# Lead-in of a recurrence-plus-experts kernel: span constants from index fills, routing constants moved ahead, and extra TensorE products

## The chip, the cores and the metric

The kernel runs on one core of one Trainium2 chip. A core has TensorE (PE, matrix products into PSUM), VectorE (DVE), ScalarE (ACT), GpSimd (POOL) and SyncE (SP, which here only issues DMAs). Each engine works through its own instruction stream and waits for the others by semaphores. The metric is the device time of one execution in microseconds.

## The reference

Three stages follow one another. The first is a recurrence with a complex, decaying state, the second a mixture of experts whose tokens are assigned greedily by score, the third a gated product.

```python
# a: B, H, S, D = 4, 8, 768, 48
mag = np.sqrt(a_re * a_re + a_im * a_im)
scale = np.minimum(mag, 0.999) / (mag + 1e-06)
a_re_n, a_im_n = (a_re * scale, a_im * scale)
for t in range(S):
    ar, ai = (a_re_n[:, :, t, :, None], a_im_n[:, :, t, :, None])
    new_re = ar * S_re - ai * S_im
    new_im = ar * S_im + ai * S_re
    kv = np.einsum('bhd,bhe->bhde', k[:, :, t], v[:, :, t])
    S_re, S_im = (new_re + kv, new_im)
    y[:, :, t] = np.einsum('bhd,bhde->bhe', q[:, :, t], S_re)
# x: y as 3072 tokens of 384
logits = x @ w_gate                  # 8 experts, 384 tokens each, assigned greedily
h = np.maximum(x[mask] @ w1[e], 0.0)
out[mask] = h @ w2[e]
a = x @ w_a
b = x @ w_b
y = (a * b @ w_out).astype(np.float32)
```

## The kernel before

The recurrence is computed in 24 tiles of 128 time steps (`G = 24`, six for each batch entry). A factor of the state is written as magnitude and phase, so that a product over a stretch of time becomes a sum of logarithms and a sum of angles, and these sums are matrix products with constant triangular matrices. Magnitudes and angles are made for two tiles at a time (a pair, `m`), everything else tile by tile (`g`, with buffer `u` = 0 or 1).

All order is written out by hand: each engine has a `start`, a loop `body` of which two run per pass of a hardware loop, and a `finish`. A body works on three tiles at once (`pre`, `mid`, `late`). The change touches only `start`, the lead-in, on TensorE, VectorE and GpSimd.

For the first tile the lead-in goes as follows. ScalarE and VectorE make `mag2`, `log_mag`, `log_twice` and `log_r`, the logarithms of the decays, from `a_re` and `a_im`. TensorE sums `log_r` to block middles with the constant `to_mid` (`sum_mids`) and to chunk ends with `mid_to_end` (`sum_ends`); ScalarE takes exponentials of these as `dec` and `to_end` (`decays`). TensorE also sums `log_r` over spans of several lengths with the constant `spans` (`sum_spans`, twice, for two halves of the heads), and ScalarE makes `span_dec` of these (`span_decays`). In parallel `den`, its inverse `den_inv`, the ratio and its arctangent `arc` (`denominator`, `inverse`, `invert`, `ratio`, `arctan`) give the angle `theta` (`angle`). TensorE sums `theta` over time (`sum_phase`: three products, of which two f32 ones are two instructions each in the trace); VectorE takes whole turns off (`turns`, `phase`, in `reduce_phase`), and ScalarE makes sines and cosines (`half_sines`). The sums of the second tile of a pair need the reduced phase of the first. GpSimd multiplies queries and keys by `dec` (`decay_qk`, into `qk_dec`) and by the sines (`rotate_first`, into `rot`), and keys by `to_end` (`kxt`). Then TensorE turns queries and keys (`turn`, L856) and the products with masked blocks (`gram_near`, `gram8` and so on) begin.

`spans` is a matrix of 128 x 66 zeros and ones. Column by column it says which time steps belong to a span. GpSimd makes it in `other_constants` with one memset and two selects for each group of columns, each select waiting for the one before (`step`). GpSimd also makes the constants of the routing, which is done some 400 us later (`constants_of_route`); in the kernel before they stand behind the first decays. A semaphore, `const_made`, counts four groups of constants: TensorE waits for the third before the first span sums, VectorE waits for the third before its first mask and for the fourth before its first choice of experts.

## Time and profile before

| | us |
|---|---|
| median of 3 runs | 1131.27 |
| lowest, highest | 1130.80, 1132.38 |
| the profiled execution, its own time | 1131.56 |
| its span in the trace | 1129.8 |

| engine | busy us | share of the span |
|---|---|---|
| PE, products | 1063.9 | 94% |
| PE, weight loads | 977.6 | 87% |
| DVE | 811.5 | 72% |
| ACT | 507.1 | 45% |
| POOL | 449.6 | 40% |

A timeline row gives the start, the duration, the engine, the line, the operation, what it writes and reads, and how many instructions were merged; in brackets stands how long the engine was idle before it and what ended that. Ends of products are modelled, so rows of TensorE that follow one another overlap a little; the distance from start to start is the better measure there. In a row of windows PEclk is the granted clock of TensorE as a share of 2.4 GHz. The experts and the third stage fill the span from about 440 us on; the recurrence takes the first 395 us.

### The profile page before, as it was taken

How to read it: one execution, taken by the hardware profiler on the slowest of the kernel's cores; microseconds unless marked ns; L12 is line 12 of the kernel's file. 1: busy time of each engine (PE TensorE's matmuls, PEld its weight loads, DVE VectorE, ACT ScalarE, POOL GpSimd, SP SyncE). 2: the span in 40 equal slices, each digit the busy share in tenths (PEclk: the TensorE clock that was granted, in tenths of full speed). 3: DMA queues.
4: the chain of work that ended last, by engine and by line, in shares of the span. 5: the costliest groups of instructions: out<-in, count | busy, mean ns of one | idle time of the engine just before them, and what ended most of it. 6: DMA issues, size and time to landing. Idle time of an engine off the chain costs nothing.

```text
span 1129.8 us, 36406 instructions
## 1 busy us (share of the span) xinstructions
PE 1063.9 (94%) x14126; PEld 977.6 (87%) x14126; DVE 811.5 (72%) x1812; ACT 507.1 (45%) x953; POOL 449.6 (40%) x473
## 2 busy tenths in 40 slices
PE   2899999999999927999999999999999999999998
PEld 1588888888888816899999999999999999999998
DVE  6779999999998877865865865865864864874222
ACT  7757777777776332224314323323323313323422
POOL 7556565655666326713303403403403502502501
PEclk9989999999999958999999999999999999999999
DMA  6333344444433154030030030030030030030000
GB/s 133 62 73 80 83 91 91 91 91 91 89 85 85 33 175 133 29 122 13 21 118 16 21 112 22 21 112 22 21 112 22 19 114 22 14 119 21 15 8 21
DMA packets 163640, 73.99 MB, mean 65 GB/s; under 512 B 140016, under 2 KB 158192, under 8 KB 163568
## 3 DMA queue, kind: packets, MB, share of 16 engines
q1 hardware_dynamic: 160496, 63.73, 21.5%
q0 software_dynamic: 3072, 9.44, 2.6%
q8 instruction: 28, 0.46, 0.2%
q14 instruction: 44, 0.36, 0.1%
HBM read 63.71 MB, written 9.44 MB: 65 GB/s over the span
## 4 chain that ended last, share of the span: by engine, by line
PE 58%; DVE 4%; issue 1%; DMA 1%; POOL 0%; ACT 0%; DVEq 0%; ACTq 0%; POOLq 0%; SPq 0%
PE tb L2217 27%; PE acc L1839 7%; PE acc L1841 7%; PE acc L1840 7%; PE tb L1839 2%; PE tb L1841 2%; PE tb L1840 2%; DVE slot L152 1%; PE ps_r L1749 1%; PE tb L1822 0%; DVE thr L145 0%; PE tb L2170 0%; PE tb L2174 0%; PE tb L2171 0%; DMA w2s<-in_moe_w 0%
## 5 line engine op out<-in xcount | busy, mean ns | idle before, releaser
L2028 ACT CAST ab_high<-ab 128x384 fp32r<-128x384 f32 x95 | 49.0, 516 | 224.0 <-DVE ab L2113 224.0
L1888 POOL TENSOR_TENSOR w_low<-w1s,w_high 128x384 fp32r<-128x384 f32 x64 | 65.7, 1035 | 144.1 <-ACT w_high L1967 144.1
L2113 DVE TENSOR_TENSOR ab<-tb,a_sb 128x384 f32<-128x384 f32 x95 | 52.9, 556 | 96.9 <-PE tb L2217 91.5
L1812 POOL DMA_INDIRECT xg<-x_rows,tok_next x24 | 25.7, 1072 | 219.9 <-issue 219.9
L2217 PE MATMUL tb<-x_high,wb_high 128*128 128x384 f32 x288 | 99.6, 346 | 0.0
L1839 PE MATMUL acc<-wo_high,ab_high 128*128 128x384 f32 x288 | 98.2, 341 | 0.1
L2217 PE MATMUL tb<-x_high,wa_high 128*128 128x384 f32 x288 | 97.5, 338 | 0.0
L1841 PE MATMUL acc<-wo_high,ab_low 128*128 128x384 f32 x288 | 97.3, 338 | 0.0
L1840 PE MATMUL acc<-wo_low,ab_high 128*128 128x384 f32 x288 | 97.1, 337 | 0.0
L2217 PE MATMUL tb<-x_high,wb_low 128*128 128x384 f32 x288 | 96.6, 336 | 0.0
L2116 DVE TENSOR_TENSOR ab_low<-ab,ab_high 128x384 fp32r<-128x384 f32 x95 | 53.6, 564 | 59.7 <-ACT ab_high L2028 59.7
L2217 PE MATMUL tb<-x_high,wa_low 128*128 128x384 f32 x288 | 96.4, 335 | 0.0
L2018 ACT COPY a_sb<-tb 128x384 f32<-128x384 f32 x96 | 46.1, 481 | 110.1 <-PE tb L2217 104.3
L1162 DVE TENSOR_TENSOR x<-ps_t,span_dec 112x512 f32<-112x512 f32 x144 | 90.0, 680 | 0.0
L152 DVE TENSOR_TENSOR slot<-best,thr 128x768 bf16<-128x768 f32 (+1 forms) x80 | 88.3, 1122 | 0.9
L1894 POOL TENSOR_TENSOR w_low<-w2s,w_high 128x384 fp32r<-128x384 f32 x64 | 73.1, 1142 | 37.5 <-ACT w_high L1978 37.2
L557 POOL TENSOR_TENSOR kxt<-rot,to_end 128x384 f32<-128x384 f32 x48 | 48.3, 1027 | 98.0 <-DVE log_r L1226 50.4
L2044 DVE SCALAR_TENSOR_TENSOR hid_low<-tb,hid_high 128x384 fp32r<-128x384 f32 x64 | 35.5, 555 | 58.5 <-ACT hid_high L2004 57.5
L524 POOL TENSOR_TENSOR qk_dec<-qk,dec 128x384 f32<-128x384 f32 x48 | 59.2, 1234 | 23.5 <-ACT dec L632 23.1
L1839 PE MATMUL acc<-hid_high,w_high 128*128 128x384 f32 x192 | 66.9, 349 | 1.5 <-DVE hid_low L2044 1.5
L2217 PE MATMUL tb<-x_low,wa_high 128*128 128x384 f32 x288 | 65.5, 335 | 0.0
L2217 PE MATMUL tb<-x_low,wb_high 128*128 128x384 f32 x288 | 65.4, 334 | 0.0
(375 smaller groups left out, 3018.6 us busy)
## 6 DMA issues: line engine op xcount, KB each, us to landing
w1s<-in_moe_w SPq DMA_DIRECT2D x8, 1536.0 KB
w2s<-in_moe_w SPq DMA_DIRECT2D x8, 1152.0 KB, 9.4
a_re_in<-in_a_re SPq DMA_DIRECT2D x30, 192.0 KB, 3.1
a_im_in<-in_a_im SPq DMA_DIRECT2D x30, 192.0 KB, 3.7
qk<-in_q SPq DMA_DIRECT2D x24, 192.0 KB, 2.7
qk<-in_k SPq DMA_DIRECT2D x24, 192.0 KB, 3.4
vv<-in_v SPq DMA_DIRECT2D x48, 96.0 KB, 2.8
x_rows<-ysb SPq DMA_DIRECT2D x24, 192.0 KB, 3.0
```

The lines of the kernel that those rows point to most:

```text
L152: return v.tensor_tensor(t["slot"][:, cols, :], scores[:, cols].unsqueeze(2).broadcast_to([P, n, NTH]), t["thr"][:, min(i, 1), :].unsqueez ...
L524: nc.gpsimd.tensor_tensor(qk_dec[:, :, cs], qk[:, u, :, cs], dec[:, :, cs], ALU.mult).then_inc(s["qk_decayed"], 1)
L1162: nc.vector.tensor_tensor(view(xw[n][:, hs, :]), mixed, by, ALU.mult).then_inc(s[f"scaled{w}"], 1)
L1839: nc.tensor.matmul(out_ap, left[0], right[0], start=start, stop=False)
L1840: nc.tensor.matmul(out_ap, left[0], right[1], start=False, stop=False)
L1841: return nc.tensor.matmul(out_ap, left[1], right[0], start=False, stop=stop)
L1888: nc.gpsimd.tensor_tensor(w1p[1][:, f % NW1, :, :], w1_tile(f), w1p[0][:, f % NW1, :, :].bitcast(F32), ALU.subtract).then_inc(s["w1_low"], 1)
L1894: nc.gpsimd.tensor_tensor(w2p[1][:, f % 2, :], w2s[:, f, :], w2p[0][:, f % 2, :].bitcast(F32), ALU.subtract).then_inc(s["w2_low"], 1)
L2028: nc.scalar.copy(abp[0][:, f % 2, :], ab[:, f % 2, :]).then_inc(s["ab_high"], 1)
L2113: nc.vector.tensor_tensor(ab[:, f % 2, :], tb[(2 * f + 1) % 4][:, 0:CAP], a_sb[:, f % 2, :], ALU.mult).then_inc(s["ab_made"], 1)
L2116: nc.vector.tensor_tensor(abp[1][:, f % 2, :], ab[:, f % 2, :], abp[0][:, f % 2, :].bitcast(F32), ALU.subtract).then_inc(s["ab_low"], 1)
L2217: mm = nc.tensor.matmul(tb[(2 * f + m) % 4][:, 0:CAP], w[:, k, :], x[:, k, :], start=(n == 0), stop=(n == len(terms) - 1))
```

## The change

The change has four parts, all in the lead-in.

1. GpSimd no longer selects `spans` out of ones. It fills two index tiles of 128 x 66 (`sides`, which are borrowed from `turns`), one with the distance from each column's first time step and one with that to its last, in 16 `iota` instructions that don't wait for each other. VectorE takes the smaller of the two and compares it with zero (`make_spans`), behind `log_decay(0, 0)` and ahead of `square_sum(1)`. TensorE waits for these two VectorE instructions instead of the third group of constants.
2. On GpSimd `constants_of_route` is moved from behind the first decays to ahead of them.
3. TensorE gets seven products of `to_mid` and `log_r` into `ps_u`, which nobody reads, between the span sums and the first phase sum.
4. It gets one more such product between the first phase sum and the second.

```diff
+    def span_sides(pool, sides):
+        kw = dict(allow_small_or_imprecise_dtypes=True)
+
+        def side(view, pattern, base, cm):
+            nc.gpsimd.iota(view, pattern=pattern, base=base, channel_multiplier=cm, **kw).then_inc(sides_made, 1)
+
+        for n, w in enumerate(LEVELS):
+            first, last = (x[:, n * NB:(n + 1) * NB].rearrange("p (a s n) -> p a s n", s=2, n=w // W0) for x in sides)
+            pairs, blk = P // (2 * w), w // W0
+            side(first[:, :, 0, :], [[-2 * w, pairs], [-W0, blk]], -half, 1)
+            side(last[:, :, 0, :], [[2 * w, pairs], [0, blk]], w - 1, -1)
...
     def other_constants(pool):
-        step(pool, nc.gpsimd.memset(spans[:], 1.0))
-        for n, w in enumerate(LEVELS):
-            level = spans[:, n * NB:(n + 1) * NB].rearrange("p (a s n) -> p a s n", s=2, n=w // W0)
-            pairs, blk = P // (2 * w), w // W0
-            select(pool, level[:, :, 0, :], [[-2 * w, pairs], [-W0, blk]], -half, 1)
-            select(pool, level[:, :, 0, :], [[2 * w, pairs], [0, blk]], w - 1, -1)
...
+        sides = [turns[:, n * NSPAN:(n + 1) * NSPAN] for n in range(2)]
...
                 def start():
                     sum_constants(pool)
+                    span_sides(pool, sides)
                     other_constants(pool)
+                    constants_of_route(pool, step, t)
+                    pool.sem_inc(const_made, 1)
                     pool.wait_ge(zeroed, 1)
                     for hf in range(2):
                         decay_qk(0, 0, hf)
-                    constants_of_route(pool, step, t)
-                    pool.sem_inc(const_made, 1)
                     for hf in range(2):
                         rotate_first(hf)
...
+                def keep_running(products):
+                    for _ in range(products):
+                        nc.tensor.matmul(ps_u[:, 0, 0:HD], to_mid[:], log_r[:, 0, :], start=True, stop=True)
...
                     pe.wait_ge(s["decays_made"], after("decays_made", 0))
-                    pe.wait_ge(const_made, 3)
+                    pe.wait_ge(spans_ready, 2)
                     sum_spans(0, 0, 0)
                     pe.wait_ge(s["ends_made"], after("ends_made", 0))
                     sum_spans(0, 0, 1)
+                    keep_running(FIRST_RUN)
                     sum_phase(0, 0, None, ps_y)
+                    keep_running(1)
                     sum_phase(0, 1, None, ps_y)
...
+                def make_spans():
+                    dve.wait_ge(sides_made, 4 * len(LEVELS) + 4)
+                    nc.vector.tensor_tensor(spans[:], sides[0], sides[1], ALU.min).then_inc(spans_ready, 1)
+                    dve.wait_ge(spans_ready, 1)
+                    nc.vector.tensor_scalar(spans[:], spans[:], 0.0, None, ALU.is_ge).then_inc(spans_ready, 1)
...
                     log_decay(0, 0)
+                    make_spans()
                     square_sum(1)
```

The order on TensorE in the lead-in, before the change, from the first sum of `log_r` (L864) by the span sums (L876) and the two phase sums (L889 to L891) on:

```order
L864 MATMUL ps_e<-log_r,to_mid 128x384
L868 MATMUL ps_r<-log_r,mid_to_end 128x384
L876 MATMUL ps_e<-spans,log_r 64x66 x8
L876 MATMUL ps_r<-spans,log_r 64x66 x8
L889 MATMUL ps_y<-theta,tri_turns 128x384
L890 MATMUL ps_y<-left,tri_half 128x384
L891 MATMUL ps_y<-phase,last_row 128x384
L889 MATMUL ps_y<-theta,tri_turns 128x384
```

And after it, where the lines have moved by ten (L1019 is the new helper):

```order
L874 MATMUL ps_e<-log_r,to_mid 128x384
L878 MATMUL ps_r<-log_r,mid_to_end 128x384
L886 MATMUL ps_e<-spans,log_r 64x66 x8
L886 MATMUL ps_r<-spans,log_r 64x66 x8
L1019 MATMUL ps_u<-log_r,to_mid 128x384 x7
L899 MATMUL ps_y<-theta,tri_turns 128x384
L900 MATMUL ps_y<-left,tri_half 128x384
L901 MATMUL ps_y<-phase,last_row 128x384
L1019 MATMUL ps_u<-log_r,to_mid 128x384
L899 MATMUL ps_y<-theta,tri_turns 128x384
```

Seven products now stand ahead of the first phase sum and one ahead of the second; nothing else moved on this engine.

The order on GpSimd around the first decays (L524) before the change, from the last selects of `spans` to the first routing constants:

```order
L222 AFFINE_SELECT spans<-spans 128x2 x2
L274 MEMSET going_on 112x24
L275 MEMSET going_on 112x4
L276 MEMSET causal 128x64
L222 AFFINE_SELECT causal<-causal 64x64 x2
L524 TENSOR_TENSOR qk_dec<-qk,dec 128x2x192 x2
L159 MEMSET ones 128x128
```

And after it, from the last routing constants over the decays (now L533) to the first rotation (L540):

```order
L180 MEMSET count 128x8
L180 MEMSET given 128x192
L181 MEMSET one_row 1x128
L183 MEMSET parts_of_step 128x1 x4
L533 TENSOR_TENSOR qk_dec<-qk,dec 128x2x192 x2
L540 TENSOR_TENSOR rot<-qk_dec,cos_sin 128x4x2x48
```

The decays stand directly ahead of the rotation now, and all routing constants ahead of the decays.

## Rows read from the trace of the kernel before

**Rows 1.** Windows: us; PE, PEld, DVE, ACT, POOL busy (count); PEclk; DMA share, GB/s.

```profile
14.00:31.00 17.00, 8.18 (x41) 4.35 (x41) 12.66 (x14) 13.28 (x19) 12.49 (x38) 1.00 0.48 95
53.00:57.00 4.00, 1.70 (x112) 1.45 (x112) 3.96 (x7) 3.17 (x4) 1.96 (x2) 0.93 0.31 60
57.00:66.00 9.00, 8.90 (x93) 6.86 (x93) 6.17 (x9) 5.69 (x10) 6.83 (x6) 0.50 0.47 93
66.00:75.00 9.00, 9.00 (x210) 7.39 (x211) 6.11 (x10) 3.16 (x7) 1.12 (x2) 0.96 0.26 60
```

**Rows 2.** Timeline of TensorE in the lead-in: start, us, what, idle before.

```profile
19.26 1.15 PE L876 MATMUL ps_e<-spans,log_r 128*64 128x66 f32 x16 [2.33 <-POOLq L279]
...
26.58 1.65 PE L889 MATMUL ps_y<-theta,tri_turns 128*128 128x384 f32 x2 [5.29 <-DVE theta L1240]
...
31.16 1.62 PE L889 MATMUL ps_y<-theta,tri_turns 128*128 128x384 f32 x2 [1.33 <-DVE phase L1250]
...
34.18 1.49 PE L864 MATMUL ps_e<-log_r,to_mid 128*128 128x384 f32 x2
35.46 1.06 PE L868 MATMUL ps_r<-log_r,mid_to_end 128*128 128x384 f32 x2
36.35 1.04 PE L856 MATMUL ps_t<-ident,rot 128*112 128x128 f32 x8
```

**Rows 3.** Timeline of GpSimd in the lead-in.

```profile
8.96 8.55 POOL L222 TENSOR_SCALAR_AFFINE_SELECT spans<-spans 128x8 f32<-128x8 f32 x16
...
19.44 2.97 POOL L524 TENSOR_TENSOR qk_dec<-qk,dec 128x384 f32<-128x384 f32 x2 [0.37 <-POOL causal L222]
...
23.57 0.14 POOL L166 IOTA weight<- 128x8 f32 x1
...
28.59 0.57 POOL L182 MEMSET parts_of_step<- 128x1 f32 x4
32.65 1.00 POOL L531 TENSOR_TENSOR rot<-qk_dec,cos_sin 128x384 f32<-128x384 f32 x1 [3.49 <-ACT cos_sin L693]
```

**Rows 4.** Timeline of ScalarE in the lead-in.

```profile
17.37 0.48 ACT L632 ACTIVATE dec<-ps_e 128x384 f32<-128x384 f32 x1
...
21.61 0.83 ACT L672 ACTIVATE den_inv<-den 128x768 f32<-128x768 f32 x1
...
31.05 0.52 ACT L690 ACTIVATE cos_sin<-phase 128x384 f32<-128x384 f32 x1 [2.59 <-DVE phase L1250]
```

**Rows 5.** Timeline of VectorE in the lead-in.

```profile
13.97 0.96 DVE L1199 SCALAR_TENSOR_TENSOR mag<-mag,im 128x768 f32<-128x768 f32 x1 [0.20 <-ACT im L686]
...
19.91 1.64 DVE L1205 TENSOR_TENSOR den<-den,mag 128x768 f32<-128x768 f32 x1
...
25.57 0.96 DVE L1240 SCALAR_TENSOR_TENSOR theta<-left,arc 128x768 f32<-128x768 bf16 x1 [0.26 <-ACT arc L711]
```

**Rows 6.** Timeline of TensorE in the first two loop passes.

```profile
63.14 1.65 PE L889 MATMUL ps_r<-theta,tri_turns 128*128 128x384 f32 x2
...
73.17 0.89 PE L864 MATMUL ps_e<-log_r,to_mid 128*128 128x384 f32 x2
73.89 0.81 PE L868 MATMUL ps_r<-log_r,mid_to_end 128*128 128x384 f32 x2
...
77.52 0.91 PE L889 MATMUL ps_r<-theta,tri_turns 128*128 128x384 f32 x2
...
78.43 0.81 PE L891 MATMUL ps_r<-phase,last_row 128*128 128x384 f32 x2
```

**Rows 7.** Groups by line of VectorE, 396 to 440 us: busy, mean ns; idle.

```profile
L145 DVE TENSOR_SCALAR thr<-iota,steps,lows 128x64 f32<-128x64 f32 x5 | 2.0, 393 | 0.2
```

**Rows 8.** Timeline of all engines in the first loop pass.

```profile
47.31 0.85 ACT L699 ACTIVATE cos_sin<-phase 128x768 f32<-128x768 f32 x1 [0.53 <-POOL rot L532]
...
53.04 0.69 PE L915 MATMUL ps_s<-qd,kd 112*64 112x64 f32 x16 [1.56 <-ACT kd L626]
...
55.83 0.68 PE L926 MATMUL ps_s<-x 112*8 112x8 f32 x64 [2.10 <-DVE x L1162]
```

More of the change, by code:

```diff
@@ L51 @@
 WARM_UP = 16
+FIRST_RUN = 7
 BETWEEN_TILES = (2, 2, 1)
@@ L212, in attention @@
     zeroed = sem("zeroed")
+    sides_made = sem("sides_made")
+    spans_ready = sem("spans_ready")
     steps = [0]
@@ L256, in sum_constants @@
         pool.sem_inc(const_made, 1)
-    def other_constants(pool):
-        step(pool, nc.gpsimd.memset(spans[:], 1.0))
-        for n, w in enumerate(LEVELS):
-            level = spans[:, n * NB:(n + 1) * NB].rearrange("p (a s n) -> p a s n", s=2, n=w // W0)
-            pairs, blk = P // (2 * w), w // W0
-            select(pool, level[:, :, 0, :], [[-2 * w, pairs], [-W0, blk]], -half, 1)
-            select(pool, level[:, :, 0, :], [[2 * w, pairs], [0, blk]], w - 1, -1)
-            select(pool, level[:, :, 1, :], [[-2 * w, pairs], [0, blk]], -w, 1)
-            select(pool, level[:, :, 1, :], [[2 * w, pairs], [W0, blk]], w + half - 1, -1)
-        since = spans[:, Q_AT:Q_AT + NB].rearrange("p (h n) -> p h n", n=C // W0)
-        select(pool, since, [[-C, P // C], [0, C // W0]], 0, 1)
-        select(pool, since, [[C, P // C], [W0, C // W0]], half - 1, -1)
-        whole = spans[:, TOT_AT:TOT_AT + NJ]
-        select(pool, whole, [[-C, NJ]], 0, 1)
-        select(pool, whole, [[C, NJ]], C - 1, -1)
+    def span_sides(pool, sides):
[7 more added lines that the diff above has]
+            side(last[:, :, 0, :], [[2 * w, pairs], [0, blk]], w - 1, -1)
+            side(first[:, :, 1, :], [[-2 * w, pairs], [0, blk]], -w, 1)
+            side(last[:, :, 1, :], [[2 * w, pairs], [W0, blk]], w + half - 1, -1)
+        first, last = (x[:, Q_AT:Q_AT + NB].rearrange("p (h n) -> p h n", n=C // W0) for x in sides)
+        side(first, [[-C, P // C], [0, C // W0]], 0, 1)
+        side(last, [[C, P // C], [W0, C // W0]], half - 1, -1)
+        first, last = (x[:, TOT_AT:TOT_AT + NJ] for x in sides)
+        side(first, [[-C, NJ]], 0, 1)
+        side(last, [[C, NJ]], C - 1, -1)
+    def other_constants(pool):
         step(pool, nc.gpsimd.memset(going_on[:], 1.0))
```

## Prediction

> **What bounds the kernel now.** I read the page's span and slices first, then the timeline of each engine over the first 75 us, where everything touched by the change lies, then the windows for the granted clock. TensorE is the engine that sets the pace of the loop: from 66 us on it is busy nearly without a gap (9.00 us of 9.00 between 66 and 75 [rows 1]), so whatever moves the start of the loop moves the end by as much. The lead-in is another matter. There TensorE stands idle for 2.33 us until the last span constant of GpSimd is ready, then 5.29 us until `theta` is made, then 1.33 us until the first phase is reduced [rows 2]. The chain that ends last in the lead-in runs: `theta` (VectorE) at 26.53, first phase sum (TensorE) 26.58 to 29.83, two VectorE instructions, three ScalarE instructions from 31.05, GpSimd's rotation from 32.65, and beside it the second phase sum, 31.16 to 34.39; the first turn of queries and keys starts at 36.35 [rows 2 to 5].
>
> The reader should see one thing in the durations. The windows print a granted clock of 1.00 for 14 to 31 us, but the first phase product pair takes 1.65 us there, as it does at 63.14 in the stretch 57 to 66 us whose granted clock is 0.50, and 0.91 at 77.52, in the loop at full clock [rows 1, 2, 6]. So I take the lead-in to run at the lower level (1.2 GHz) until the row at 35.46, whose 1.06 us lies between the 1.49 of the row before it and the 0.81 of the same product at 73.89: the clock rose inside it, after TensorE had worked from 31.16 without a break.
>
> **Spans by index fills.** Removed are one memset and 16 selects on GpSimd, 8.96 to 17.51 [rows 3]. Added are 16 index fills; a fill of 128x8 took 0.14 us, 0.20 with its wait [rows 3], so 16 of them are 2.2 to 3.2 us and end at 11 to 12 us. VectorE gets two instructions on 128x66 behind the making of `log_r` at 13.78. A small VectorE instruction on 128x64 cost 0.39 us [rows 7], so at most 0.8 us together, 0.4 if they cost half that. The next one on VectorE would start at 14.2 to 14.6 in place of 13.97 [rows 5] and end by 15.6; ScalarE takes its result no earlier than 15.39, being busy until then. Price 0 to 0.2 us, hidden by ScalarE's queue. The new wait on VectorE has the whole lead-in of that engine queued behind it, but the fills are done 2 us before it is reached.
>
> TensorE's span sums now wait for `dec`, ready at 17.85 [rows 4], not for 19.1. They start near 18.05, 1.2 us sooner. This is worth less than it looks. ScalarE's copy of them is followed by the second inverse, which starts at 21.61 because VectorE's `den` ends at 21.55 [rows 4, 5], and `den` does not depend on spans. So `theta` comes 0 to 0.7 us sooner, the 0.7 being what `den` takes above its usual 0.96 beside GpSimd's decays. I take 0.3: `theta` at about 26.2.
>
> **Routing constants before the decays.** They take 6.8 us, from the end of the decays at 22.4 to 29.16 [rows 3]. GpSimd finishes the fills at 11 to 12, the other constants (1.5 us) at 12.5 to 13.5, these at 19.3 to 20.3: the decays begin about when they do now (19.44). The idle time of GpSimd before the rotation, 3.49 us at 32.65 [rows 3], would otherwise have been needed for them once the sines come sooner. Price 0 now; without the move the rotation could not start before 29.2. SyncE's wait for the decays and its reloads of `qk` stay where they are.
>
> The `den` row shows 1.64 us while GpSimd's decays ran, against 0.96 for an instruction of the same size at 13.97 [rows 5]. The Trainium skill, page "SBUF — State Buffer", section "SBUF: two separate sides", says that a VectorE instruction with two SBUF inputs and a GpSimd one that reads SBUF hold their shared pair of ports for the whole instruction, the other blocked. By that rule an unlucky start of the decays could put `den` a further half instruction back, `theta` at 27.5 and the sum at -2.3 instead of -2.8; the trace agrees in kind.
>
> **Products that keep TensorE running.** Seven products of 128x384 f32 stand between the span sums and the first phase sum, one more before the second. Span sums last 2.0 us (19.26 to 21.29), so the seven begin at about 20.0. A product costs 1.28 us at the lower level (34.18 to 35.46) and 0.72 at the higher (73.17 to 73.89) [rows 2, 6]. Ends: all low, 9.0 us, over at 29.0; all high, 5.0 us, over at 25.0. TensorE will have worked from 18.05 without a break, and in the nearest row, 35.46, the clock rose within a run of just such work. So I put the rise in the middle of the seven, end 27.0, which is later than `theta`: the first phase sum starts at X = 27.0, 0.4 us later than now. That is the price of the products; the return is the faster clock after them.
>
> From X on, at the higher level: phase sum 1.72 us (77.52 to 79.24) instead of 3.25 [rows 2, 6]; 1.22 until ScalarE's first sine step (29.83 to 31.05); 1.60 until GpSimd (31.05 to 32.65); two rotation products, 1.95; 0.06 to TensorE. The turn can start at X + 6.55 = 33.55. TensorE's own queue: the eighth product (0.72) fits into the 1.33 us gap; second phase sum from X + 3.05, 1.72; sums of `log_r` for the next tile, 0.72 each and the tail, free at X + 6.3. So GpSimd's rotation ends last, just. Against 36.35 now that is -2.8 us.
>
> **After that.** Up to 52 us TensorE, VectorE and ScalarE run tightly together at the higher clock, before as after; all of it shifts. The first loop pass has two waits, for ScalarE's copy at 53.04 and for VectorE's scaling at 55.83 [rows 8]. The first hangs on GpSimd's rotation of the second tile (ScalarE at 47.31 waits for it), and GpSimd's rotation itself is only 2.4 us sooner there, since its start moves less than TensorE's; the copy is then 0.4 us later relative to the rest, under the 2.10 us for which TensorE waits on VectorE next [rows 8]. So 2.8 us stay. The loads of the lead-in are asked for by events that shift as well.
>
> **Sum.** -2.8 us against the profiled execution, 1131.56 us (span 1129.8 and 1.8 around it), is 1128.8. The median shown is 0.3 below that execution: 1128.5.
>
> **Rivals.**
> Clock late: all seven products at the lower level, X = 29.0, the rise just after. The turn starts at 35.55, -0.8: 1130.5. [...] Against: 9 us of work without a break, twice what preceded the rise seen. The Trainium skill, page "TensorE: Matmul & The Clock Gate", Part 1, reports 6, 11 or 14 slow matmuls for one kernel from run to run; by that any end between 25.0 and 29.0 is possible, the time moving from 1127.7 (`theta` then ends last) to 1130.5, and no row of this one trace can show such a spread.
>
> First pass: after the idle stretches before 53.04 and 55.83 the clock is down from about 56.4 (0.93 over 53 to 57) to about 66.7 (0.96 over 66 to 75); between them it reads 0.50 with TensorE 8.90 us busy of 9 [rows 1, 8]. Shifted work may meet the fall and the rise elsewhere. If the low stretch lasts 4 us longer, half of that is lost: -0.8, 1130.5. If it does not come at all, some 10 us of work at half speed become 5, of which waits for VectorE leave about 4 to gain: 1124.5. The idle stretches are still there, which speaks against that.
>
> Slower, by the clock: the lower level lasts through the products and both phase sums. Then the products only delay: X = 29.0 instead of 26.58, all else as now, +2.4, 1133.7. It decides so whenever the phase sums are slow and X is past 26.6; with fast ones X would have to be past 29.8, which seven products cannot reach.
>
> Slower, by the fills: if a fill cost what the selects did on average (0.53 us), they would end at 17.2 and VectorE would stand 3.4 us at its new wait, with `square_sum`, inverse and ratio behind it: with the gain above, about 1132 to 1134. It decides from about 14.5 us on. Against: the 0.14 us row, taken while VectorE was at work.
>
> **Chances.** Forecast (X 26.0 to 27.6, so 1127.4 to 1129.2) 0.56; clock late 0.13; longer low stretch 0.16; no low stretch 0.08; slower by the clock 0.04; slower by the fills 0.03. A measurement of this kernel can tell about 0.2% (2.3 us) from no change; the forecast is just past it, so a little of its 0.56 counts as the same. Faster 0.61, same 0.32, slower 0.07. The range goes from 1126.3, inside the case without a low stretch, to 1130.9, past the two cases at 1130.5.
>
> **What would show it.** Seven products from about 18 + 2 us, the later ones 0.72 us apart; first phase pair about 0.9 us long instead of 1.65; ScalarE's first sine step near 30; first turn at 33 to 34; a stretch of granted clock 0.50 still about 10 us long from 53 to 64; `spans` on VectorE without idle before it. It is wrong if the products are all 1.28 apart, if the idle time before `theta` comes back as products that end after 28, or if the turn comes 2.8 us sooner and the loop at 75 us does not.

## The result, and the profile after

The changed kernel took 1129.52 us (median of 11 executions, 1127.54 to 1131.2); the kernel before, in the same comparison, 1133.41 (11 executions, 1128.74 to 1134.77). The ratio is 0.997, 95% interval 0.9957 to 0.9982. The forecast was 1128.5, range 1126.3 to 1130.9.

One comparison isn't the last word. Both kernels were run again beside the experiments. The changed one gave 1132.08 (1125.57 to 1134.94, ratio 0.9993 [0.9974, 1.0011]) and 1130.99 (1128.2 to 1135.97, ratio 0.9999 [0.9985, 1.0013]). The one before, compared with itself, gave 1132.92, ratio 1.0019 [1.0007, 1.0031]: an interval that leaves out 1 for two equal kernels, so such an interval is too narrow. With all executions put together, 33 of the changed kernel have a mean of 1130.67 and 94 of the one before 1132.45: −1.8 us, with an interval of about 0.8 either way. Single executions scatter by some 2 us. The first comparison was a favourable one: its means lie 3.3 us apart (1.3 either way), those of the later executions, 22 against 83, only 1.1 (1.0 either way), and of the three medians of the changed kernel only the first lies inside the range of the forecast.

The profiled execution of after took 1129.78 us, its span 1128.0, against 1131.56 and 1129.8. The lead-in first. TensorE (start, us, what, idle before):

```profile
17.72 1.15 PE L886 MATMUL ps_e<-spans,log_r 128*64 128x66 f32 x16 [0.74 <-ACT dec L642]
...
19.67 6.66 PE L1019 MATMUL ps_u<-log_r,to_mid 128*128 128x384 f32 x14
26.17 0.81 PE L899 MATMUL ps_y<-theta,tri_turns 128*128 128x384 f32 x2
...
27.62 0.81 PE L1019 MATMUL ps_u<-log_r,to_mid 128*128 128x384 f32 x2
29.12 0.88 PE L899 MATMUL ps_y<-theta,tri_turns 128*128 128x384 f32 x2 [0.69 <-DVE phase L1266]
...
32.70 0.51 PE L866 MATMUL ps_t<-ident,rot 128*112 128x128 f32 x3 [0.60 <-POOL rot L541]
```

Of the three gaps in [rows 2] (2.33, 5.29, 1.33 us) 0.74 and 0.69 are left. The phase pair takes 0.81 instead of 1.65, and the first turn starts at 32.70 instead of 36.35: 3.65 us sooner in this pair of traces.

GpSimd, VectorE and ScalarE, in that order:

```profile
8.75 1.94 POOL L265 IOTA turns<- 128x8 f32 x16 [0.17 <-POOL end_bias L258]
...
20.51 1.99 POOL L533 TENSOR_TENSOR qk_dec<-qk,dec 128x384 f32<-128x384 f32 x2 [0.37 <-POOL parts_of_step L183]
30.59 1.00 POOL L540 TENSOR_TENSOR rot<-qk_dec,cos_sin 128x384 f32<-128x384 f32 x1 [8.09 <-ACT cos_sin L703]
```

```profile
13.74 0.31 DVE L1277 TENSOR_TENSOR spans<-turns 128x66 f32<-128x66 f32 x1
14.09 0.26 DVE L1279 TENSOR_SCALAR spans<-spans 128x66 f32<-128x66 f32 x1
...
19.72 0.96 DVE L1221 TENSOR_TENSOR den<-den,mag 128x768 f32<-128x768 f32 x1
...
24.68 0.96 DVE L1256 SCALAR_TENSOR_TENSOR theta<-left,arc 128x768 f32<-128x768 bf16 x1 [0.26 <-ACT arc L721]
```

```profile
20.72 0.84 ACT L682 ACTIVATE den_inv<-den 128x768 f32<-128x768 f32 x1 [0.47 <-DVE den L1221]
...
29.01 0.52 ACT L700 ACTIVATE cos_sin<-phase 128x384 f32<-128x384 f32 x1 [1.29 <-DVE phase L1266]
```

Sixteen fills took 1.94 us where sixteen selects took 8.55 [rows 3]; the two added VectorE instructions have no wait before them; `theta` comes 0.89 us sooner than in [rows 5], and ScalarE's sine 2.04 sooner than in [rows 4]. GpSimd waits 8.09 us for the sines, where it filled part of that time before.

TensorE in the first loop pass, and the windows (us, five engines' busy time and count, granted clock, DMA):

```profile
49.59 0.69 PE L925 MATMUL ps_s<-qd,kd 112*64 112x64 f32 x16 [0.91 <-ACT kd L636]
52.32 0.68 PE L936 MATMUL ps_s<-x 112*8 112x8 f32 x64 [2.05 <-DVE x L1178]
```

```profile
54.00:56.00 2.00, 2.00 (x33) 1.59 (x32) 1.95 (x3) 1.50 (x4) 1.59 (x1) 0.55 1.10 221
56.00:58.00 2.00, 2.00 (x48) 2.00 (x47) 1.75 (x3) 2.00 (x4) 1.66 (x3) 0.59 0.14 25
58.00:66.00 8.00, 8.00 (x209) 6.56 (x206) 5.90 (x10) 2.95 (x6) 3.61 (x4) 1.00 0.46 102
```

The same two waits as in [rows 8] are there, with 0.91 and 2.05 us, but the stretch at the lower clock behind them (1.2 GHz) is 3.4 us long, from about 54.2 to 57.6, and not the 10 us of [rows 1]. So in this trace the loop is 6.37 us ahead at its second pass and the recurrence ends 5.24 ahead. At the end of the program 1.8 are left. Where the difference goes is seen by taking marks from both traces (us):

| | before | after | difference |
|---|---|---|---|
| first turn | 36.35 | 32.70 | −3.65 |
| first logits of the loop | 49.35 | 46.55 | −2.80 |
| second loop pass | 72.58 | 66.21 | −6.37 |
| recurrence done | 395.12 | 389.88 | −5.24 |
| first expert's tokens turned | 433.82 | 428.59 | −5.23 |
| second expert's tokens turned | 523.45 | 521.77 | −1.68 |
| last expert's | 1038.74 | 1036.99 | −1.75 |

Between the first turn and the first logits 0.85 us of the lead goes. TensorE's next wait, for `theta` of the following pair, is longer now. Before, then after:

```profile
37.77 0.91 PE L889 MATMUL ps_y<-theta,tri_turns 128*128 128x384 f32 x2 [0.39 <-DVE theta L1240]
```

```profile
34.70 0.91 PE L899 MATMUL ps_y<-theta,tri_turns 128*128 128x384 f32 x2 [0.94 <-DVE theta L1256]
```

The first expert costs 3.55 us. There VectorE's comparison instructions and GpSimd's subtractions meet. Before, VectorE (first two rows) and GpSimd:

```profile
459.58 0.31 DVE L145 TENSOR_SCALAR thr<-iota,steps,lows 128x64 f32<-128x64 f32 x1
459.93 1.66 DVE L152 TENSOR_TENSOR slot<-best,thr 128x768 bf16<-128x768 f32 x1
```

```profile
459.69 1.09 POOL L1894 TENSOR_TENSOR w_low<-w2s,w_high 128x384 fp32r<-128x384 f32 x1 [0.24 <-ACT w_high L1978]
```

After, the same:

```profile
454.33 1.15 DVE L146 TENSOR_SCALAR thr<-iota,steps,lows 128x64 f32<-128x64 f32 x1
455.52 2.53 DVE L153 TENSOR_TENSOR slot<-best,thr 128x768 bf16<-128x768 f32 x1
```

```profile
454.43 1.01 POOL L1917 TENSOR_TENSOR w_low<-w2s,w_high 128x384 fp32r<-128x384 f32 x1 [0.24 <-ACT w_high L2001]
```

And what TensorE waits for next, before and then after:

```profile
464.17 0.46 PE L1749 MATMUL ps_r<-choice,slot 128*128 128x16 bf16 x12 [0.53 <-DVE slot L152]
...
473.07 0.46 PE L1749 MATMUL ps_r<-choice,slot 128*128 128x16 bf16 x12 [0.38 <-DVE slot L152]
```

```profile
459.78 0.46 PE L1772 MATMUL ps_r<-choice,slot 128*128 128x16 bf16 x12 [1.40 <-DVE slot L153]
...
470.11 0.47 PE L1772 MATMUL ps_r<-choice,slot 128*128 128x16 bf16 x12 [1.80 <-DVE slot L153]
```

In both kernels the small `thr` starts 0.10 to 0.11 us ahead of GpSimd's subtraction. Before, it is done in 0.31 us; after, it is held until GpSimd has finished. The waits of TensorE grow from 0.91 to 3.20 us together, and after the second of them the clock drops (0.83 in 468 to 472 us, 0.74 in 472 to 476), which it did not before. The two effects can be told apart over all traces below: `thr` is held in six of them, and the first expert takes 93.18 to 93.23 us in the three where the clock also drops and 90.59 to 91.98 in the three where it doesn't. That the two engines hold each other up is here only an argument; the experiments take it up. The Trainium skill, page "SBUF — State Buffer", section "SBUF: two separate sides", says that of a GpSimd instruction and a VectorE one which runs in a mode with two ports or has two SBUF inputs, whichever starts first gets the shared pair of ports for its whole instruction. In which mode `thr` runs, no run here shows. By the rows the loser started first by 0.10 us, so either the records' starts don't show the moment that decides or the rule doesn't hold to a tenth of a microsecond.

### The profile page after: what moved, and what is told of

The parts are those of the page before. It is cut to its first block, busy times and chain, and to the rows that moved or that the text cites. A ratio compares the mean times of both kernels' runs of the same rounds, so it can differ in the third digit from the quotient of the medians.

```text
span 1128.0 us, 36439 instructions
## 1 busy us (share of the span) xinstructions
PE 1065.5 (94%) x14142; PEld 979.2 (87%) x14142; DVE 813.4 (72%) x1814; ACT 506.8 (45%) x953; POOL 441.7 (39%) x472
## 4 chain that ended last, share of the span: by engine, by line
PE 59%; DVE 3%; issue 2%; DMA 1%; POOL 0%; ACT 0%; DVEq 0%; ACTq 0%; POOLq 0%; SPq 0%
PE tb L2240 27%; PE acc L1862 7%; PE acc L1864 7%; PE acc L1863 7%; PE tb L1862 2%; PE tb L1864 2%; PE tb L1863 2%; PE ps_r L1772 1%; DVE slot L153 1%; DVE thr L146 0%; PE tb L1845 0%; PE tb L2193 0%; PE tb L2197 0%; PE tb L2194 0%; DMA w2s<-in_moe_w 0%
## 5 line engine op out<-in xcount | busy, mean ns | idle before, releaser
L2067 DVE SCALAR_TENSOR_TENSOR hid_low<-tb,hid_high 128x384 fp32r<-128x384 f32 x64 | 35.5, 554 | 58.5 <-ACT hid_high L2027 57.6
L533 POOL TENSOR_TENSOR qk_dec<-qk,dec 128x384 f32<-128x384 f32 x48 | 57.8, 1205 | 23.2 <-ACT dec L642 22.8
```

The costliest lines, as they stand in the source:

```text
L533: nc.gpsimd.tensor_tensor(qk_dec[:, :, cs], qk[:, u, :, cs], dec[:, :, cs], ALU.mult).then_inc(s["qk_decayed"], 1)
```

## The experiments

Twelve kernels were run. Four had one part of the change undone, alone or enlarged, three were the kernels themselves again, and the rest concern the first expert and the eighth product. X is the start of the first phase sum, "turn" that of the first turn.

| kernel | X | turn | low clock, first pass | recurrence done | first expert |
|---|---|---|---|---|---|
| before | 26.58 | 36.35 | 10.2 | 395.12 | 89.63 |
| before again | 28.61 | 36.79 | 3.4 | 392.72 | 89.54 |
| after | 26.17 | 32.70 | 3.4 | 389.88 | 93.18 |
| after again | 26.90 | 33.56 | 10.2 | 393.27 | 91.98 |
| after, third | 26.66 | 33.33 | 3.4 | 390.87 | 93.23 |
| no products | 26.77 | 35.86 | 3.4 | 392.85 | 90.59 |
| products only | 28.75 | 35.41 | 10.2 | 397.02 | 93.18 |
| routing behind | 27.37 | 34.04 | 10.2 | 395.51 | 89.52 |
| twelve products | 28.71 | 35.24 | 10.2 | 396.65 | 91.76 |
| no eighth | 25.97 | 32.56 | 3.4 | 391.11 | 89.67 |
| quiet, before | 28.35 | 36.37 | 10.2 | 396.16 | 86.15 |
| quiet, after | 26.00 | 32.67 | 3.4 | 391.42 | 86.18 |
| tie broken, before | 28.97 | 38.63 | 6.8 | 396.58 | 89.62 |
| tie broken, after | 27.65 | 34.84 | 3.4 | 394.00 | 89.41 |

### The change without its products

```
-                    keep_running(FIRST_RUN)
                     sum_phase(0, 0, None, ps_y)
-                    keep_running(1)
                     sum_phase(0, 1, None, ps_y)
```

> The changed kernel without its eight extra products; index fills and the moved routing constants stay. Theory (the products, by the clock, carry the gain): the first phase sum starts with theta near 25.7 us, at the slow pace (pair 1.65 us), the first turn of queries and keys starts near 35.4 us, 0.9 sooner than in the kernel before (36.35) and 2.7 later than in the changed one (32.70); time about 0.9 us below the kernel before. Rival (the earlier spans carry it): the first turn stays below 34 us and the time is 3 us or more below the kernel before.

Measured: 1130.83 us (1128.98 to 1132.74), ratio 0.9991 [0.9978, 1.0005]. TensorE then stands still until `theta` and runs its first phase sum at the lower clock:

```profile
26.77 1.65 PE L899 MATMUL ps_y<-theta,tri_turns 128*128 128x384 f32 x2 [7.57 <-DVE theta L1254]
...
31.35 1.62 PE L899 MATMUL ps_y<-theta,tri_turns 128*128 128x384 f32 x2 [1.33 <-DVE phase L1264]
```

The turn is at 35.86, 0.5 to 0.9 us sooner than in the two traces of before. So with the other parts alone little is gained at the turn; both pairs are slow again, as in [rows 2]. X is 1 us later than expected, because the decays started 0.10 us before `den` here too and held it (1.71 us). In this trace the span sums themselves took only 0.69 us, at the higher clock, which was up from 17.7 to 21.1 and fell while TensorE stood still. So the products do two things: they bring the clock up and they keep it up. Against the three plain traces of after they are worth 2.3 to 3.2 us at the turn.

The timed executions don't show this. The ten without products have a mean of 1130.81, the 33 of the changed kernel 1130.67, a difference of 0.1 with an interval of 1.0 either way; against the 31 of the kernel before that ran beside them they are 1.6 us faster (0.9 either way). What the products give at the turn is read from traces alone, and how much of it reaches the end of the program is not shown.

### The products alone

```
+                def keep_running(products):
+                    for _ in range(products):
+                        nc.tensor.matmul(ps_u[:, 0, 0:HD], to_mid[:], log_r[:, 0, :], start=True, stop=True)
...
+                    keep_running(7)
                     sum_phase(0, 0, None, ps_y)
+                    keep_running(1)
                     sum_phase(0, 1, None, ps_y)
```

> The kernel before with only the seven products and the one product added; spans by selects, routing constants behind the decays. Theory: the products start at 21.3 us behind the span sums, the clock rises among them 1.5 us later than in the changed kernel, they end near 27.8, and the first turn starts at 34.3, 2.0 us sooner than before; time about 2.0 below. Rival (the parts need each other: without early spans seven products run late and delay the phase sum as much as the clock returns): first turn at 35.5 or later, time within 1 us of the kernel before.

Measured: 1133.22 (1127.08 to 1136.96), ratio 0.9996 [0.9978, 1.0015]. GpSimd's selects, then TensorE:

```profile
8.96 9.82 POOL L222 TENSOR_SCALAR_AFFINE_SELECT spans<-spans 128x8 f32<-128x8 f32 x16
```

```profile
21.43 1.15 PE L876 MATMUL ps_e<-spans,log_r 128*64 128x66 f32 x16 [4.10 <-POOLq L279]
...
28.75 0.91 PE L889 MATMUL ps_y<-theta,tri_turns 128*128 128x384 f32 x2
```

The selects took 9.82 us here, and 9.71 in the second trace of before, not the 8.55 of [rows 3]; the sums wait 4.10 to 4.14 us for GpSimd, not 2.33. All that hangs on them comes 2 us later, X at 28.75. Taken one by one, ten of the sixteen selects of [rows 3] took 0.19 to 0.24 us and six 0.81 to 0.96, and each of the six ended within 0.1 us after a VectorE instruction of 0.96 us; in the slowest trace, with 10.03 us for all, eight were long. The turn lies between the theory (34.3) and the rival (35.5 or later), and the time is within 1 us of the kernel before, as the rival said: by the means −0.3 us, 2.0 either way. Both parts are needed at the turn: the products bring the fast phase sums (turn − X is 6.66, as with the whole change), the fills bring the early start. In the first trace of before the fills seemed worth 0.3 us because that execution had the selects at their fastest.

### The routing constants behind the decays again

```
                     other_constants(pool)
-                    constants_of_route(pool, step, t)
-                    pool.sem_inc(const_made, 1)
                     pool.wait_ge(zeroed, 1)
                     for hf in range(2):
                         decay_qk(0, 0, hf)
+                    constants_of_route(pool, step, t)
+                    pool.sem_inc(const_made, 1)
```

> The changed kernel with the routing constants back behind GpSimd's first decays. Theory: the decays start at 17.9 us, the constants end near 28, before the first sines (30.45), so the rotation starts at 30.6 as in the changed kernel, first turn at 32.7, time equal to the changed kernel within 0.3 us. Rival (the move matters): the rotation starts after 31 us, or VectorE's den takes 1.6 us beside the decays instead of 0.96 and theta comes 0.7 later; first turn past 33.2.

Measured: 1131.35 (1127.82 to 1134.2), ratio 0.9992 [0.9973, 1.0012]. The decays now start at 18.01, as soon as `dec` is there, and VectorE pays:

```profile
18.36 1.37 DVE L1248 TENSOR_SCALAR left<-a_re_in 128x768 bf16<-128x768 f32 x1
19.65 1.75 DVE L1234 SCALAR_TENSOR_TENSOR log_twice<-log_mag 128x768 f32<-128x768 f32 x1
21.32 1.04 DVE L1221 TENSOR_TENSOR den<-den,mag 128x768 f32<-128x768 f32 x1
```

In the first trace of after, where the decays start later, those take 0.55, 0.95 and 0.96. `theta` starts at 26.36 instead of 24.68, X is 27.37, and the turn 34.04. GpSimd's rotation is not late for it (turn − X 6.67). So the theory of an unchanged turn failed, and the rival held by other instructions than the `den` that it named. The move gives nothing to GpSimd, which still waits 5.26 us before the rotation here; it keeps the decays away from VectorE's two instructions ahead of `den`, for 0.5 to 1.3 us at the turn in these single traces. The times don't tell the two kernels apart (means 1131.10 and 1130.67).

### Both kernels again

> The changed kernel once more, for a second trace. In the first trace it led the kernel before by 3.65 us at the first turn, by 5.2 us at the end of the recurrence and by 1.7 us after the first expert. Theory A (the loss in the first expert is chance: where VectorE's comparisons of the routing fall against GpSimd's splitting of weights): the lead at the first turn is 3.6 again, the lead behind the first expert differs from 1.7 by 1 us or more. Theory B (the loss belongs to the change): it is 1.5 to 2.0 again.

> The changed kernel, a third trace and more timed runs. Two traces gave the first phase sum at 26.17 and 26.90 us and the first turn 6.5 to 6.7 us behind it. Theory (the turn follows the first phase sum, and that follows the clock's rise among the products): first phase sum between 25.7 and 28, turn 6.5 to 6.7 later; the low stretch of the clock in the first loop pass is either about 3.4 or about 10.2 us long, as in all traces so far, and decides 3 us by itself. Rival: another length, or a loop that is not rigid between its second pass and 355 us. Ratio to the kernel before between 0.996 and 0.9995.

> The kernel before once more, as a control and for a second trace. Theory (in the kernel before the lead-in does not depend on when the clock rises until after theta): first phase sum at 26.58 again, first turn between 34.5 and 38 us as the clock rises earlier or later; low stretch 3.4 or 10.2 us; the time from the first gather of tokens to that of the second expert (89.6 us in the first trace) differs by more than 0.5 us, without any change in the code. Rival: all of these repeat within 0.3 us, and what differed in the changed kernel belongs to the change. Ratio 1.000 within its interval.

The times stand in the first section. Several of the expectations failed. X of the kernel before did not repeat (28.61, not 26.58), nor did its first expert differ from trace to trace (89.54 and 89.63); the ratio of the third set of the changed kernel, 0.9999, lay outside what was expected; and in its second trace the lead at the turn was 2.8 us, not 3.6, and behind the first expert there was none left. In both further traces of the changed kernel the decays start 0.09 to 0.10 us before `den` and hold it (here the second trace: GpSimd, then VectorE):

```profile
20.09 2.67 POOL L533 TENSOR_TENSOR qk_dec<-qk,dec 128x384 f32<-128x384 f32 x2 [0.37 <-POOL parts_of_step L183]
```

```profile
20.18 1.71 DVE L1221 TENSOR_TENSOR den<-den,mag 128x768 f32<-128x768 f32 x1
```

That puts X at 26.66 and 26.90, past the end of the products, which were over by 25.8. In both of them the loss in the first expert is there again (`thr` 1.15 and 1.16 us; 91.98 and 93.23), and in the second trace of before it is not (0.31; 89.54). The low stretch of the first pass is 10.2 us in one of the three traces of after and 3.4 in one of the two of before. So most of the extra gain of the first pair of traces at the second pass (6.4 us against the 2.8 at the loop's first logits) is scatter that either kernel has.

### GpSimd quiet in the experts

In both kernels GpSimd's subtractions `w_low` of the first expert and those of the later pieces of the third stage are replaced by fills with zeros, so these low parts of the weights are left out of the products. Of three such places one is shown.

```
+                if isinstance(p, int):
+                    nc.gpsimd.memset(w2p[1][:, f % 2, :].bitcast(F32), 0.0).then_inc(s["w2_low"], 1)
+                    return
```

> The kernel before, with GpSimd's subtractions for the first expert (low halves of w1, w2, and of w_a, w_b but for the first four pieces) replaced by memsets that read nothing; the low halves are left out of the computation there. Theory (the loss in the first expert is VectorE's comparisons being held up by GpSimd's two-input work): every comparison of 128x768 in 440 to 480 us takes about 1.3 us (1.28 to 2.53 with the subtractions) and the thresholds 0.31; from the first gather to that of the second expert it takes less than 89.6 us. Rival (the clock or a DMA makes the loss): the comparisons are as long as before.

> The changed kernel with the same part left out (low halves of the first expert's weights by memset). Theory: the stretch from the first gather to that of the second expert is as long as in the kernel before with the same part left out, within 0.4 us, where it was 3.6 us longer in the first pair of traces (93.18 against 89.63); the lead at the end of the recurrence then reaches the end. Rival: it stays 2 us or more longer.

Measured: 1129.01 and 1124.71 us, one execution each; the first expert 86.15 and 86.18 us. With nothing for VectorE to meet on GpSimd the two kernels' first experts are equal to 0.03 us, and both 3.4 us shorter than the better one of the real kernels. VectorE's comparisons of 128x768 take 0.95 to 0.96 us there, not the 1.3 that were expected; with the subtractions they take up to 2.60. So the loss is between these two engines. The recurrence, done 4.74 us sooner in this pair, is still ahead by 4.68 when the second expert begins.

### The tie broken

A fill of 128x64 ahead of one subtraction on GpSimd, whose start it delays by 0.12 us.

```
+    pause = sb("pause", [P, 64])
...
+                if isinstance(p, int) and f == FT1 - 2:
+                    nc.gpsimd.memset(pause[:], 0.0)
                 nc.gpsimd.tensor_tensor(w2p[1][:, f % 2, :], w2s[:, f, :], ...
```

> The kernel before with one small memset (128x64) on GpSimd ahead of the low part of the seventh w2 tile of the first expert, nothing left out. In eight traces VectorE's thresholds and GpSimd's subtraction start 0.09 to 0.11 us apart there, and the thresholds take 0.31 or 1.15 us, by which the first expert takes 89.5 or 90.6 to 93.2 us. Theory (a tie for the shared port): GpSimd comes 0.1 us later, VectorE always wins, the stretch from the first gather to that of the second expert is 89.5 us, and the median falls 0 to 1.5 us below the kernel before. Rival: the thresholds still take 1.15, or the delay costs TensorE its own wait; stretch over 90.

> The changed kernel with the same memset. Theory (the change is worth 3 us up to the loop, and part of it was lost in the timed runs by the tie going against it more often): stretch of the first expert 89.5 us, low clock after 440 us gone, time 3 us below the kernel before with the same memset (1129 against 1132), ratio to the kernel before 0.997. Rival (the change itself is worth only the 1.6 us that 33 runs against 71 gave): it lies 1 to 2 us below the kernel before with the memset.

Measured: before with it 1132.74 (1128.25 to 1136.09), ratio 0.9994 [0.9977, 1.001]; after with it 1128.69 (1126.02 to 1131.24), ratio 0.9958 [0.9942, 0.9974], both against the same 23 executions of before. VectorE, GpSimd and TensorE of the changed kernel with it:

```profile
458.30 0.31 DVE L146 TENSOR_SCALAR thr<-iota,steps,lows 128x64 f32<-128x64 f32 x1
```

```profile
458.36 0.15 POOL L1919 MEMSET pause<- 128x64 f32 x1 [0.22 <-ACT w_high L2004]
458.48 1.00 POOL L1920 TENSOR_TENSOR w_low<-w2s,w_high 128x384 fp32r<-128x384 f32 x1
```

```profile
471.77 0.47 PE L1773 MATMUL ps_r<-choice,slot 128*128 128x16 bf16 x12 [0.38 <-DVE slot L153]
```

`thr` is back at 0.31 us, TensorE's wait at 0.38, the first expert at 89.41. This version has the lowest mean of all kernels that compute everything and were timed more than once. Its lead over its own partner is 3.6 us (means 1128.61 and 1132.23, interval about 1.8 either way), against 1.8 for the pair without the fill. That fits a lead which is kept when the tie is won; the two leads differ by no more than their intervals, so it isn't proof. For the kernel before the fill brings nothing that the times can tell.

The trace's own times, in thousandths of a microsecond, show how narrow the tie is. In the six traces where `thr` is held, GpSimd's subtraction starts 0.092 to 0.097 us after it and takes 1.01; in the four where `thr` goes first, 0.101 to 0.105 after it and takes 1.09; with the fill 0.181 to 0.185. No trace lies on the wrong side.

In the changed kernel's trace with the fill the lead-in itself was an unlucky one: the decays began at 18.77 and held both `log_twice` and `den`, X was 27.65 after 1.85 us of idle time, and the clock fell inside the first phase sum:

```profile
28.56 1.36 PE L901 MATMUL ps_y<-phase,last_row 128*128 128x384 f32 x2
29.72 1.49 PE L1019 MATMUL ps_u<-log_r,to_mid 128*128 128x384 f32 x2
31.26 1.29 PE L899 MATMUL ps_y<-theta,tri_turns 128*128 128x384 f32 x2
```

### More products, and one less

`FIRST_RUN = 12` instead of 7, and the change without its `keep_running(1)`.

> The changed kernel with twelve products in place of seven. Theory (seven end about when theta is made; each further one delays the first phase sum at the fast pace, 0.64 us): first phase sum at 29.4 to 30.1, first turn 6.6 later, 36.0 to 36.7, so the whole lead of the lead-in is gone. Rival (there is slack behind the first phase sum): first turn below 35.

> The changed kernel without the product between the two phase sums. Theory (one product fills a gap of 1.5 us that the clock would bear): second phase sum's pair stays at 0.88 us, first turn 6.5 to 6.7 behind the first phase sum, as with it. Rival (it is needed): the clock falls, the pair takes 1.6 us, the turn comes 7.5 us or more behind.

Measured: 1135.29 and 1127.55 us, one execution each. Twelve products:

```profile
19.98 8.89 PE L1019 MATMUL ps_u<-log_r,to_mid 128*128 128x384 f32 x24
28.71 0.81 PE L899 MATMUL ps_y<-theta,tri_turns 128*128 128x384 f32 x2
```

They push X to 28.71 and the turn to 35.24, about 2 us later than seven do, with nothing returned. Expected were 29.4 to 30.1 and 36.0 to 36.7, five fast products on top of the X of the two traces at hand. But the X of 26.90 had been set by `theta` and not by the products, and here the clock rose as early as in the second product, not in the third as for the X of 26.17. Without the eighth:

```profile
25.97 0.84 PE L899 MATMUL ps_y<-theta,tri_turns 128*128 128x384 f32 x2
...
28.99 0.88 PE L899 MATMUL ps_y<-theta,tri_turns 128*128 128x384 f32 x2 [1.36 <-DVE phase L1265]
```

A gap of 1.36 us doesn't bring the clock down, and the turn comes at 32.56, as early as ever. The eighth product does nothing in this trace, as expected.

## Why the prediction was right, and where its terms were off

The median lies 1.0 us from the forecast. That is partly luck, as the other executions show, and some terms were off by more than the sum.

**Span fills.** 2.2 to 3.2 us forecast, 1.94 measured; two VectorE instructions 0.57 us, hidden, as said. The price of 0 stands. Mis-sized is what they save: `theta` was put 0.3 us sooner against the one trace at hand (made at 26.2); it was made at 25.64, 26.85 and 26.61. The two traces of the untouched kernel have X at 26.58 and 28.61, and its two variants that alter only the experts 28.35 and 28.97. The selects took 9.42 to 10.03 us in three of these four and 8.55 in one, the fills never more than 1.95, so the typical gain is larger than the sum says. The slower rival by the fills is out.

**Routing constants.** Forecast to end at 19.3 to 20.3, measured 20.14 in the first trace, 0.4 to 0.7 sooner in the other two; forecast price 0. At the rotation it is 0. But the price overlooked that the move also sets when the decays meet VectorE: in the one trace with it undone, `theta` came 0.5 to 1.7 us later than in the three traces of after. The warning of the prediction that an unlucky start of the decays would hold `den` (sum −2.3 instead of −2.8) came true in two further traces of after (`den` 1.71 and 1.72 us) and not in the first (0.96).

**Products.** Forecast X = 27.0 (25.0 to 29.0), measured 26.17, 26.90, 26.66, and 26.00 and 27.65 in the variants with altered experts. The fast product was mis-sized: 0.64 us (26.17 to 26.81), not the 0.72 taken from [rows 6]. Seven took 6.50, 5.4 and 5.7 us. From start to start the first took 1.44 in all three traces; then followed 1.28 and 1.20 in the first trace, 0.72 in the second and 1.05 in the third, and 0.64 or 0.65 for each after that. So the rise came in the third, early in the second, and in the middle of the second product; the forecast's middle of the seven is near the first of these. In the other two `theta` set X and not the products.

**From X to the turn.** X + 6.55 forecast; 6.53, 6.66 and 6.67 measured, GpSimd's rotation last, by 0.60. The turn: 33.55 forecast, 32.70, 33.56 and 33.33 measured. This was the term on which the sum rested, and it held; the rivals in which the clock comes late or not at all are out in all of these.

**From the turn to the loop.** "All of it shifts" does not hold. In the first pair of traces the turn led by 3.65 us and the first logits by 2.80; 0.55 of that is the longer wait for `theta` of the next pair (0.94 against 0.39 us). The forecast of 2.8 for the loop was met there by a turn that came 0.85 us sooner than forecast and a loss of 0.85 that it left out.

**First pass.** A low stretch of about 10 us was forecast to stay, with two rivals in which it gets longer or goes. The runs show a third thing: its length changes from execution to execution, 3.4 or 10.2 us with either kernel, once 6.8. It is worth some 3 us, and the forecast had no term for it; the sign that it named, a low stretch of about 10 us, was not there in the first trace. Four of the five traces with the whole changed lead-in have the short one and one of four with the old lead-in; that is too few to say that the change makes it likelier, or that it doesn't.

**What follows.** "So 2.8 us stay" holds to the end of the recurrence. The mean over the five traces with the whole changed lead-in (three plain, quiet, tie broken) against the four of before (plain twice, quiet, tie broken) is −3.6 us at the turn, −3.3 at the first logits, and −3.3 at the end of the recurrence. It does not hold in the first expert, which the prediction didn't look at: the three plain traces of after took 91.98 to 93.23 us there, the two of before 89.54 and 89.63. So the time came out near the forecast by two errors that partly cancel: a lead of 3.3 instead of 2.8, and a tie lost later. The difference of all executions, −1.8 ± 0.8, is smaller than the forecast −2.8, and at 0.16% within what was called the same; only the first comparison, with 0.3%, was past that line. Nor do the times say which part brings it: in the comparison with 31 executions of before, the fills and the move without products gave −1.6 us, the whole change −1.3 and the products alone −0.3, with intervals of 0.9, 1.8 and 2.0.

**What stays open.** The end of the recurrence, behind the last pass that runs alike in all traces, takes 40.7 to 43.6 us; in four of the fourteen traces the clock is low for 3.4 us in it. Its mean is 41.2 us over the four traces of before and 42.6 over the five of after, so some 1.4 us of the lead at that point (4.7) go there, a part of it by such a low stretch (two of the five of after have one, at 43.2 and 43.6 us, the other three take 41.7 to 42.4); the traces with the products alone (43.4) and without them (41.9) don't say which part does it, and no experiment was made on it. Nor is it settled why the changed kernel loses the tie: the gap between the two starts is 0.104 and 0.105 us in the two traces of before and 0.092 to 0.095 in the three of after, and nothing in the change touches either instruction. Kernels with the change undone in part fall on both sides (lost without products and with products alone, won with the constants moved back and without the eighth product), so it isn't one part of the change. How often either kernel loses it in executions that were not profiled is not known.

## What to carry to other kernels

A gain in a lead-in is real only as far as it is followed through every later place where two engines meet: compare marks of both traces along the whole program, and look where the difference changes. Take two or three traces of the kernel before you price a term; one execution showed the selects 1.2 us faster and the low stretch three times longer than another did. Idle time of TensorE ahead of a chain of its own sums can be filled with spare products, but only as many as end before the awaited operand comes: twelve cost about 2 us at the turn that seven did not. And a gain read from traces wants timed runs of the kernel without that part: here they did not confirm what the products gave.

## What the hardware showed that was not expected

- A small VectorE instruction (`thr`, 128x64) took 0.31 or 1.15 us according to whether GpSimd's subtraction, whose record starts after it, held it: with a gap of 0.092 to 0.097 us always, with 0.101 to 0.105 never (ten traces); where it was held, the first expert took 1.0 to 3.7 us more.
- GpSimd's fills by index (128x8, 0.12 us each) took 1.94 to 1.95 us for sixteen in all nine traces that have them, though VectorE's `mag` (8.66 to 9.62 in the second trace of after) ran beside the first ones; behind it VectorE stood idle for most of the rest. Selects in place of the same size took 8.55 to 10.03 us for sixteen, the long ones ending with a VectorE instruction.
- TensorE's granted clock in the first pass stayed at its lower level (1.2 GHz) for 3.4, 6.8 or 10.2 us over the fourteen traces, and for 3.4 or 10.2 in traces of the same program.
- A gap of 1.36 us between sums left the clock up in one trace; in another it fell for 3.4 us, 1 us after a gap of 1.85 us with products ahead of it. No other run varies such a gap.
- A product of 128x384 f32 took 1.28 us from start to start at the lower level and 0.64 at the upper in the lead-in, 0.72 in the loop [rows 6].
